# Eight second products of an expert's narrow step gathered into two stretches of four

### What is the reference?

```python
def _moe_ref(x, domain_probs, w1, w2) -> np.ndarray:
    N, D = x.shape
    E = w1.shape[0]
    p = domain_probs / (domain_probs.sum(-1, keepdims=True) + 1e-09)
    out = np.zeros((N, D), dtype=np.float32)
    for e in range(E):
        h = np.maximum(x @ w1[e], 0.0)
        out += p[:, e:e + 1] * (h @ w2[e])
    return out.astype(np.float32)

def _moe2_ref(x, w_in, w_out) -> np.ndarray:
    h = x @ w_in
    g = h * np.cos(h)
    return (g @ w_out).astype(np.float32)
```

### What was edited?

On side 1, P1, P6, P5, P2 and P7 now stand together on TensorE, followed by second products 0 to 3, then P4 and P3, then second products 4 to 7. The first side-1 step has the same order as the others. VectorE's sums into y of a side-1 step are moved to two places accordingly. The wait for w2's parts moves to P7. On ScalarE, in side-1 steps, the copy of P1 now stands ahead of the fourth `h_high` of the step before.

```diff
@@ -44,8 +44,8 @@
 FIRST_STEP = (P1, P6, P5, P7, P2, P4, P3)
 
 
-FOLLOW = (((), (), (), (0,), (1,), (2,), (3,)), ((), (), (0,), (1,), (2, 3), (4, 5), (6, 7)))
-FOLLOW_FIRST = ((), (), (), (0,), (1, 2), (3, 4), (5, 6, 7))
+
+FOLLOW = (((), (), (), (0,), (1,), (2,), (3,)), ((), (), (), (), (0, 1, 2, 3), (), (4, 5, 6, 7)))
 DOWNS = (8, 4)
 DOWN_BANK, DOWN_BANKS = 3, 5
 R_RING = 6
@@ -577,13 +577,15 @@
                 if s >= 1:
                     act.wait_ge(s_t, 3 * s - 1)
                 act.activation(prod1[:, 0:CTS[side]], ps[:, 0, 0:CTS[side]], ACT.Copy).then_inc(s_prod1, 1)
+                if side == 1:
+
+                    h_high(s - 1, 3)
                 if s == 0:
                     t_high(BLOCKS - 1)
                     h_high(s, 0)
                     h_high(s, 1)
                     h_high(s, 2)
                 elif s == 1:
-                    h_high(0, 3)
                     w1_piece(1, 0)
                     w1_piece(1, 1)
                     h_high(s, 0)
@@ -616,7 +618,6 @@
                         w1_piece(q + 1, 2)
                     h_high(s, 1)
                     h_high(s, 2)
-                    h_high(s, 3)
                 else:
                     w2_piece(q + 1, 0)
                     h_high(s, 0)
@@ -816,17 +817,13 @@
                     w1_piece(q + 1, 0)
                 elif s > 1:
                     w2_piece(q + 1, 0)
-                if side == 1:
-                    down(s - 1, 0)
                 if s:
                     dve.wait_ge(s_prod, product_count(s, P2))
                 if 4 * s >= R_RING:
                     dve.wait_ge(s_hlo, 4 * s - R_RING + 1)
                 if s:
                     weighted(s, 0, bank_a)
-                if side == 1:
-                    down(s - 1, 1)
-                else:
+                if side == 0:
                     down(s - 1, 0)
                 dve.wait_ge(s_prod, product_count(s, P7))
                 dve.tensor_tensor(v3, bank_b, p1, ALU.add).then_inc(s_u, 1)
@@ -835,9 +832,7 @@
                 if s == 0:
                     dve.wait_ge(s_prod, product_count(s, P2))
                     weighted(s, 0, bank_a)
-                if side == 1:
-                    down(s - 1, 2)
-                else:
+                if side == 0:
                     down(s - 1, 1)
                 dve.wait_ge(s_t, 3 * s + 1)
                 weighted(s, 1, ring(s, 1))
@@ -849,12 +844,11 @@
                 elif s > 1 and not last:
                     w2_piece(q + 1, 1)
                 if side == 1:
-                    down(s - 1, 3)
+                    for i in range(KT):
+                        down(s - 1, i)
                 dve.wait_ge(s_prod, product_count(s, P4))
                 sum_of(s, 2, bank_b, p1)
-                if side == 1:
-                    down(s - 1, 4)
-                else:
+                if side == 0:
                     down(s - 1, 2)
                 dve.wait_ge(s_t, 3 * s + 2)
                 weighted(s, 2, ring(s, 2))
@@ -862,19 +856,16 @@
                     w1_piece(1, 2)
                 elif side == 0 and 0 < q < QUARTERS - 1:
                     w1_piece(q + 1, 2)
-                if side == 1:
-                    down(s - 1, 5)
                 dve.wait_ge(s_prod, product_count(s, P3))
                 sum_of(s, 3, bank_c, v2)
-                if side == 1:
-                    down(s - 1, 6)
-                else:
+                if side == 0:
                     down(s - 1, 3)
                 if s != 0:
                     dve.wait_ge(s_t, 3 * s + 3)
                     weighted(s, 3, ring(s, 3))
                 if side == 1:
-                    down(s - 1, 7)
+                    for i in range(KT, 2 * KT):
+                        down(s - 1, i)
                 if s == 1:
                     w2_piece(1, 0)
                     w2_piece(1, 1)
@@ -1069,7 +1060,7 @@
                         pe.wait_ge(s_tlo, sum(SIDE_BLOCKS[:side + 1]))
                     if i == P6 and s >= 1:
                         pe.wait_ge(s_t, 3 * s - 1)
-                    if i == (P2 if s == 1 else P5) and side == 1:
+                    if i == P7 and side == 1:
 
                         pe.wait_ge(s_wlo, w2_count(q, 1))
                     if i == P5 and s >= 1:
@@ -1083,7 +1074,7 @@
                     if i == P3:
                         pe.wait_ge(s_t, 3 * s + 1)
                     product(s, i)
-                    for d in (FOLLOW_FIRST if s == 1 else FOLLOW[side])[i]:
+                    for d in FOLLOW[side][i]:
                         down(s - 1, d)
 
             def up2(v, part):
```

### Where does the old version spend its time?

One profiled execution on the slowest core, in us unless ns is written; L12 is line 12 of the kernel. 1 busy time (PEld: TensorE's weight loads), 2 busy tenths in 40 slices (PEclk: granted clock), 3 DMA queues, 4 the chain that ended last, 5 costly groups with the idle time before them and its releaser, 6 DMA issues.

```text
span 807.1 us, 11337 instructions
## 1 busy us (share of the span) xinstructions
PE 798.9 (99%) x4372; PEld 674.5 (84%) x4372; DVE 579.6 (72%) x960; ACT 295.3 (37%) x564; POOL 227.9 (28%) x231
## 2 busy tenths in 40 slices
PE   8999999999999999999999999999999999999998
PEld 7878888888888888888888888888888888888886
DVE  5987766766766766767767657677777787777766
ACT  4853232222222222222322222256554544455442
POOL 3986343343333333333433433242000000000000
PEclk9999999999999999999999999999999999999999
DMA  9942111121110120111111011000111001110004
GB/s 328 353 133 66 40 27 39 40 66 28 42 35 27 40 79 27 40 27 40 40 27 40 27 39 40 27 27 26 30 36 39 27 27 40 39 27 27 0 1 156
DMA packets 19864, 44.81 MB, mean 56 GB/s; under 512 B 2344, under 2 KB 2392, under 8 KB 19812
## 3 DMA queue, kind: packets, MB, share of 16 engines
q1 hardware_dynamic: 19812, 44.10, 17.4%
HBM read 40.93 MB, written 3.17 MB: 55 GB/s over the span
## 4 chain that ended last, share of the span: by engine, by line
PE 93%; DVE 3%; DMA 2%; POOL 1%; issue 0%; SPq 0%; DVEq 0%; POOLq 0%
PE ps L1049 33%; PE ps L1030 27%; PE ps L1111 16%; PE ps L1130 16%; DMA att<-att_in 2%; DVE att L680 1%; POOL x_lo L380 1%; POOL h_lo L453 1%; PE ps L955 0%; DVE w_lo L719 0%; DVE x_lo L711 0%; POOL w_lo L418 0%; DVE att L703 0%; DVE att L701 0%; DVE x_lo L713 0%
## 5 line engine op out<-in xcount | busy, mean ns | idle before, releaser
L453 POOL TENSOR_TENSOR h_lo<-temps,h_hi 128x512 fp32r<-128x512 f32 (+1 forms) x128 | 135.2, 1058 | 295.5 <-ACT h_hi L568 295.5
L568 ACT ACTIVATE h_hi<-temps 128x512 fp32r<-128x512 f32 (+1 forms) x128 | 67.2, 525 | 335.6 <-DVE temps L794 335.6
L777 DVE TENSOR_TENSOR y<-ps,y 128x512 f32<-128x512 f32 x180 | 124.0, 689 | 71.7 <-PE ps L1049 71.7
L1030 PE MATMUL ps<-x_hi,w_hi 128*128 128x512 f32 (+1 forms) x448 | 150.7, 336 | 1.2 <-DVE w_lo L719 0.7
L1030 PE MATMUL ps<-x_hi,w_lo 128*128 128x512 f32 (+1 forms) x448 | 150.8, 336 | 0.0
L1049 PE MATMUL ps<-h_hi,w_hi 128*128 128x512 f32 x384 | 150.6, 392 | 0.1
L1030 PE MATMUL ps<-x_lo,w_hi 128*128 128x512 f32 (+1 forms) x448 | 150.7, 336 | 0.0
L1049 PE MATMUL ps<-h_lo,w_hi 128*128 128x512 f32 x384 | 150.5, 392 | 0.0
L1049 PE MATMUL ps<-h_hi,w_lo 128*128 128x512 f32 x384 | 149.6, 389 | 0.0
L1030 PEld LDWEIGHTS ps<-x_hi,w_hi 128*128 128x128 f32 x448 | 84.8, 189 | 14.2 <-DVE w_lo L719 1.1
L1030 PEld LDWEIGHTS ps<-x_lo,w_hi 128*128 128x128 f32 x448 | 84.7, 189 | 11.7
(11 more groups left out here) (83 smaller groups left out, 1109.7 us busy)
## 6 DMA issues: line engine op xcount, KB each, us to landing
w_raw<-w_in SPq DMA_DIRECT2D x96, 256.0 KB, 2.7
att<-att_in SPq DMA_DIRECT2D x24, 512.0 KB, 6.8
temps<-p_scr SPq DMA_DIRECT2D x4, 768.0 KB, 4.5
out<-y SPq DMA_DIRECT2D x12, 256.0 KB, 2.0
att<-dp_in SPq DMA_DIRECT2D x1, 24.0 KB
p_scr<-att SPq DMA_DIRECT2D x1, 24.0 KB
lam<-lam_in SPq DMA_DIRECT2D x1, 6.0 KB, 1.7
```

The costliest lines, as they stand in the source:

```text
L453: pool.tensor_tensor(hs_lo[side][:, f, at], ring(s, i), f32(hs_hi[side][:, f, at]), ALU.subtract).then_inc(s_hlo, 1)
L568: act.activation(hs_hi[s % SIDES][:, f, at], ring(s, i), ACT.Copy).then_inc(s_hhi, 1)
L777: dve.tensor_tensor(at, from_bank, at, ALU.add).then_inc(s_y, 1)
L1030: mm = pe.matmul(ps[:, bank, 0:CTS[side]], ww[q % 2][:, of], xx[side][:, 2 * x + k, :], start=(opens and k == 0 and n == 0), stop=(k == 1 ...
```

### What were the times without the change?

| what | before |
|---|---|
| time, median of 3 (lowest to highest) | 809.1 us (808.84 to 809.84) |
| the profiled execution's own time | 809.22 us |
| its span | 807.1 us |
| TensorE matmuls (PE) busy | 798.9 us (99%) |
| weight loads (PEld) busy | 674.5 us (84%) |
| VectorE (DVE) busy | 579.6 us (72%) |
| ScalarE (ACT) busy | 295.3 us (37%) |
| GpSimd (POOL) busy | 227.9 us (28%) |
| TensorE's share of the chain of waits that ended last | 93% |

### What did the forecast say?

TensorE bounds the kernel where the change acts, so only its matmul pace counts. About 0.94 us from fewer turns and a 0.3 us wait gone make 1.2 us off 809.1: 807.9 us, range 807.1 to 809.2.

### What happened to the run time?

The edit hardly moved the run time (-0.24%).

The changed kernel takes 807.23 us (median of 14 runs, 806.92 to 808.29); the kernel before takes 808.99 us (median of 14, 808.52 to 810.77). The ratio is 0.9976, with a 95% interval of 0.9969 to 0.9983: 1.76 us less by the medians, a little over 0.2%.

The account below looks back on a forecast made before the run.

Parts of the forecast that it names:

- within 0.2%: Whole kernel: the forecast outcome that the time changes by no more than 0.2% either way; chance 0.79.
- A turn costs 0.02 us: TensorE, side-1 steps: two turns of five stay, saving 0.06 us in fifteen steps, 0.04 in the first; about 0.94 us.
- a wait of 0.3 us for the low part of h: First side-1 step: a second product waits 0.3 us for the low part of h; the wait should go.
- two more narrow products: First side-1 step: two narrow products now stand ahead of the second product that waited 0.3 us.
- Sum: 1.2 us off 809.1: Whole kernel: about 0.94 us from turns and the 0.3 us wait make 1.2 us off 809.1.
- faster by over 0.2%: Whole kernel: the forecast outcome that the change gains more than 0.2%; chance 0.15.
- The strongest way to a slower kernel: Side-1 steps: the sum ends as before, P7 waits some 0.3 us in each of 16, 4.8 us in all: 812.7 us.
- P7's conditions: Side-1 step: P7, at 306.65, needs the sum of P6 and P1's copy; the sum should end near 305.9, in time.

### Why the kernel got faster, and where the forecast fell short

**The main cause.** In a side-1 step TensorE runs narrow matmuls (256 columns, one every 120 ns) and wide ones (512 columns, one every 226.7 ns). Each turn from narrow to wide costs it 0.02 us: the six wide matmuls behind one take 1.38 us instead of 1.36. The change cuts the turns of a step from five to two, and the step falls from 16.02 to 15.96 us, fifteen times: 0.88 us in the two traces. When the same step was given nine turns, it and the step behind it together took 31.06 us instead of 30.92, 0.02 us for each of the seven more. When the eight second products stood in one stretch, so that the wide P1 of the next step came straight behind narrow matmuls, the pair stayed at 30.92 us and P1 took the 1.38 us. So the cost hangs on the change of width, not on which product the wide matmuls compute. What in the engine makes it was not settled. The earlier copy of P1 saves nothing by itself: with it early and the last side-1 step otherwise in its old order, that step took 16.02 us again. The turns are half of the gain. The other half is two stops of TensorE that went with the reordering: 0.38 to 0.48 us in the first side-1 step, and 0.29 us in the MLP.

**The forecast.** It was 807.9 us, 1.2 us less than before and within 0.2%, from a turn's 0.02 us and one wait. Point by point:

- *A turn costs 0.02 us, three are saved in fifteen steps: 0.94 us with the first step's two.* Right for the fifteen steps: they gave 0.88 us of the 0.90 that was forecast for them. The first step's two turns were not measured apart.
- *In the first side-1 step a wait of 0.3 us for the low part of h goes: with its two turns 0.34 us.* The mechanism was right, the size too small. With that step alone put back it took 17.15 us again, against 16.67 in the changed kernel (0.48 us more) and 16.67 to 16.77 over five traces with the new order. The stop cost 0.36 us and not 0.3, because the matmul behind it is followed 0.34 us later instead of 0.23. The forecast also had two more narrow products ahead of the second product that waits; it is one, P7, whose 0.72 us were enough.
- *"Sum: 1.2 us off 809.1", turns and one wait alone.* This is the step that failed: the sum had no term for the MLP. In the old order VectorE made the fourth result of the last step at 536.10, behind its sum of second product 6, and ScalarE's splits and VectorE's first work of the MLP queued behind it. The MLP's fourth product of x @ w_in then stopped for a sum into y, which cost TensorE 0.29 us (the waits of the weight loads have 0.4 us for it). With P4 and P3 ahead of the last four second products the result is out earlier, and the stop is gone: the MLP takes 266.56 us instead of 266.85. With the last side-1 step alone put back it took 266.89.
- *Sum.* 0.88 + 0.48 + 0.29 = 1.65 us by the traces, against 1.2 forecast and 1.76 by the medians (the interval of the ratio is 1.4 to 2.5 us). The time lies in the forecast range of 807.1 to 809.2. But 0.2% is 1.62 us, and what was missing (0.29 us in the MLP, up to 0.14 in the first side-1 step) carries the change from "within 0.2%" to "faster by over 0.2%", which was given a chance of 0.15 only. By the traces neither missing piece would have done it alone, and the crossing is narrow.
- *The strongest way to a slower kernel: the copy of P1 late, P7 waits 0.3 us for the sum, 812.7 us.* It did not come, since the copy now starts 0.92 us into the step. But it was priced wrongly. With the copy put back behind the split the kernel took 816.8 us: P2 waits, for the copy itself, because it adds into P1's bank, and fourteen steps cost 0.64 us more each, the last 0.43. The forecast had checked P7's conditions and left out P2's, which the program states just above them.

**Where a page and the trace differ.** The section "Back-to-back issue gap" of the Trainium skill's page "TensorE: Matmul & The Clock Gate" gives the isolated gap of single matmuls at full clock as N/2.4 + 2.5 ns, by which an estimate is 215.8 ns for 512 columns and 109.2 for 256; for a stream of weight loads and matmuls it gives a sustained 131 ns or so at 512 columns. The trace agrees with neither: this kernel's stream of fp32r matmuls with a weight load each has 226.7 and 120.0 ns at a granted clock of 1.00 (2.4 GHz), 13.3 ns above N/2.4 at both widths, and the measurement decides. No number of the forecast hung on the page.

### What carries over to other kernels?

Where TensorE never waits, measure the distance from start to start in each kind of stretch, and compare a step with the sum of its parts: a cost that no view calls a wait, here 0.02 us at each turn from narrow to wide matmuls, shows only there, and grouping matmuls by width takes most of it off (five turns became two). A row of waits is not the price of a stop either: 0.3 us in the row cost 0.36, and 0.4 us in another cost 0.29, so the price too is read from start to start. Before work is regrouped, list for each moved operation every wait it states, not only the one that looks latest: the half of this change on ScalarE (busy for 37% of the span before) looks like a side matter, and without it the kernel is 9.6 us slower. And follow the new order over the edge of the stage: at the last step an order that puts results ahead of bulk work let the next stage run without the stop that it had before, 13.8 us into it.

### What did the runs show of the hardware that was not expected?

- A turn from 256 to 512 columns costs 0.02 us behind 3, 6, 12, 18 and 30 narrow matmuls alike. By the starts that the traces hold to the nanosecond, it is spread over the first five wide matmuls: in the kernel with nine turns they take 233.5, 235.8, 228.2, 232.5 and 230.8 ns from start to start on average, where a steady stream has 226.7, 27.5 ns more in all. The turn back gives some of it back: the first two narrow matmuls behind wide ones take 113.3 and 119.2 ns instead of 120.0, 7.5 ns less. The net is 20 ns for each pair of turns.
- A stop of TensorE costs 0.10 to 0.11 us more than the late start of the matmul that waited, because the next one is late too: with narrow matmuls it follows after 0.22 us instead of 0.12 (the kernel with P1's copy late), and with wide ones after 0.34 instead of 0.23 (in the first side-1 step and in the MLP).
